# Attention in a fused attention, expert and feed-forward kernel: TensorE's work of a pair grouped by array rows, and the last queries' maxima from a 128-row tile of high parts

### What does this kernel compute?

```python
# q, k, v: (4, 8, 576, 64)
scores = where(causal, -1e9, q @ k.T / 8)
a = softmax(scores)
local = a @ v
q_p = phi(q)                                  # elu + 1
mem_out = (q_p @ M_prev) / (q_p @ z_prev + 1e-6)
attn = g * mem_out + (1 - g) * local          # g = sigmoid(beta), per head
x = attn as (2304, 512)
# top-1 routing to 8 experts: x -> gate_w * (relu(x @ w1[e]) @ w2[e])
# then out = g(x @ w_in) @ w_out, with g the elu
```

### Which lines change?

Three things change in attention. The products over 64 rows of a unit and of a step of the maxima are issued together, and then all their masks and maxima over 128 rows; `weigh_rest` gives up its 64-row matmuls to `tail_of_values`, and the maxima's steps and `weigh_sums` take other places in the order. The last 64 queries' row scores, which were float32 products of 64 queries, come from a tile of 128 queries (448 to 575) of the high parts: keys 320 to 575 in the second step, keys 0 to 319 in the last. VectorE reduces each part and takes the smaller of the two negated maxima; it is subtracted through a selection by the last columns of the identity over 128 rows. The tail of 64 keys is issued before the masks of unit 0, and ScalarE takes its exponential first.

```diff
+        ROW_TILES = (((0, 0, P), (2 * P, 0, 3 * P)), ((P, 0, 2 * P), (S - P, MAIN // 2 + TAIL, S)),
+                     ((3 * P, 0, 4 * P),), ((S - P, 0, MAIN // 2 + TAIL),))
+        BLOCKS = (((0, 0, MAIN, 0),), ((0, MAIN, S, 0), (1, P, S, TAIL)), ((2, 2 * P, S, 0), (3, 3 * P, S, S - 2 * P)))
...
-                    sp.wait_ge(u_done, (pair - 2) * UNITS + 2)
+                    sp.wait_ge(u_done, (pair - 2) * UNITS + 1)
...
-            def row_scores(b, m, tiles):
+            def row_products(b, m, tiles):
...
+                for first, low, high in tiles:
                     for h in range(2):
+                        nc.tensor.matmul(ps[:, B_MAX + h, at:at + high - low], qhi[half(h), r, first:first + P],
+                                         khi[half(h), r, low:high], start=at == 0, stop=False)
+                    at += high - low
+
+            def row_masks(tiles):
+
+                ends = [at + high - low for at, (first, low, high) in places(tiles) if high == first + P]
+                for end in ends:
                     for h in range(2):
+                        mm = nc.tensor.matmul(ps[:, B_MAX + h, end - P:end], identb[:], negtri[:],
+                                              start=False, stop=end == ends[-1])
                 mm.then_inc(s_done, 1)
 
-            def row_scores_tail(b, m):
+            def tail_front(b, m):
 
                 r = m % 2
+                (first, low, high), = ROW_TILES[STEPS - 1]
                 for h in range(2):
-                    nc.tensor.matmul(ps[half(h), B_MAX, :], qraw[half(h), r, MAIN:S], kraw[half(h), r, 0:MAIN],
-                                     start=True, stop=True)
-                for h in range(2):
-                    nc.tensor.matmul(ps[half(h), B_MAX + 1, 0:TAIL], qraw[half(h), r, MAIN:S],
-                                     kraw[half(h), r, MAIN:S], start=True, stop=False)
-                for h in range(2):
-                    mm = nc.tensor.matmul(ps[half(h), B_MAX + 1, 0:TAIL], identb[half(h), half(h)],
-                                          negtri[half(h), half(h)], start=False, stop=True)
+                    mm = nc.tensor.matmul(ps[:, B_MAX + h, 0:high - low], qhi[half(h), r, first:first + P],
+                                          khi[half(h), r, low:high], start=True, stop=True)
                 mm.then_inc(s_done, 1)
...
+            def unit_products(b, m, u, prev):
...
+                for j, first, last, at in BLOCKS[u]:
+                    keys = slice(P * j, P * j + P)
+                    for n, (k, q) in enumerate(((khi, qhi), (klo, qhi), (khi, qlo))):
+                        for h in range(2):
+                            nc.tensor.matmul(banks[:, h, at:at + last - first], k[half(h), r, keys],
+                                             q[half(h), r, first:last], start=n == 0 and at == 0, stop=False)
+
+            def unit_masks(b, m, u):
+
+                pair, r = b * PB + m, m % 2
+                banks = unit_banks(m, u)
+                pe.wait_ge(max_done, pair * STEPS + STEPS)
+                for j, first, last, at in BLOCKS[u]:
+                    if last == S:
+                        for h in range(2):
+                            mm = nc.tensor.matmul(banks[:, h, at + MAIN - first:at + S - first],
+                                                  negmax[:, r, QT - 1, h:h + 1].to_broadcast([P, P]),
+                                                  identb[:, P - TAIL:P], start=False, stop=False)
+                for j, first, last, at in BLOCKS[u]:
+                    if first == P * j:
+                        for h in range(2):
+                            mask_keys(banks[:, h, at:at + P], slice(0, P), False)
+                    for i in range(first // P, min(last, MAIN) // P):
+                        for h in range(2):
+                            mm = nc.tensor.matmul(banks[:, h, at + P * i - first:at + P * i - first + P],
+                                                  negmax[:, r, i, h:h + 1].to_broadcast([P, P]),
+                                                  identb[:], start=False,
+                                                  stop=P * i + P == MAIN and (j, first, last, at) == BLOCKS[u][-1])
                 mm.then_inc(u_done, 1)
...
+            def tail_of_values(b, m):
+
+                r = m % 2
                 for h in range(2):
                     nc.tensor.matmul(ps[half(h), B_REST, MAIN - FRONT:S - FRONT], vtail[half(h), r, :],
                                      tailT[half(h), r, :], start=False, stop=True)
+                pe.wait_ge(front_copied, b * PB + m + 1)
+                for h in range(2):
+                    nc.tensor.matmul(ps[GROUP * h:GROUP * h + GROUP, B_FRONT, 2 * P:2 * P + TAIL],
+                                     onesf[half(h), :], tailT[half(h), r, :], start=True, stop=False)
...
-                unit(b, m, 0, prev)
-                unit_tail(b, m, prev)
-                if older:
-                    weigh_front(*last)
+                unit_products(b, m, 0, prev)
                 if behind:
                     if prev and m == 3:
                         pe.wait_ge(rank_copied, b)
                     maxima(b, m + 1, 0)
-                unit(b, m, 1, prev)
+                unit_tail(b, m, prev)
+                unit_masks(b, m, 0)
+                if behind:
+                    maxima_masks(0)
+                if older:
+                    weigh_front(*last)
+
+                unit_products(b, m, 1, prev)
+                if behind:
+                    maxima(b, m + 1, 1)
+                unit_masks(b, m, 1)
+                if behind:
+                    maxima_masks(1)
                 if older:
                     weigh_rest(*last, True)
+                    tail_of_values(*last)
+
                 if behind:
-                    maxima(b, m + 1, 1)
+                    maxima(b, m + 1, 2)
+                unit_products(b, m, 2, prev)
+                if behind:
+                    maxima_masks(2)
+                unit_masks(b, m, 2)
                 if older:
                     weigh_sums(*last, True)
-                if behind:
-                    maxima(b, m + 1, 2)
-                unit(b, m, 2, prev)
+
                 if behind:
                     maxima(b, m + 1, 3)
                 if older:
                     rows_of_front(*last)
+
                 if behind:
                     memory(b, m + 1, prev and m == 2)
...
+                part = ps[:, B_MAX, BANK - 2:BANK]
+                for at, (first, low, high) in places(ROW_TILES[step]):
+                    into = most[:, first // P, :] if first < S - P else tail_most[:] if low else part
+                    ins = nc.vector.tensor_reduce(into, ps[:, B_MAX:B_MAX + 2, at:at + high - low], AX_X,
+                                                  ALU.max, negate=True)
                 if step == STEPS - 1:
...
+                    link(ins)
+                    ins = nc.vector.tensor_tensor(most[:, QT - 1, :], tail_most[:], part, ALU.min)
                 ins.then_inc(max_done, 1)
```

More of the change, by code:

```diff
@@ L125, in gated_attention_moe_ffn @@
             denom = sb(p1, "denom", [P, 2, 2, QT])
+            tail_most = sb(p1, "tail_most", [P, 2])
             rinv = sb(p1, "rinv", [P, 2, QT])
@@ L244, in half, with places @@
             return slice(HD * h, HD * h + HD)
+        def places(tiles):
+            at = 0
+            for first, low, high in tiles:
+                yield at, (first, low, high)
+                at += high - low
         def unit_banks(m, u):
@@ L506, in _ @@
         def _(pe):
-            def mask_rows(out, at):
-                nc.tensor.matmul(out, identb[at, at], negtri[at, at], start=False, stop=True)
             def mask_keys(out, at, stop):
                 return nc.tensor.matmul(out, negtri[at, at], identb[at, at], start=False, stop=stop)
-            def row_scores(b, m, tiles):
+            def row_products(b, m, tiles):
                 r, at = m % 2, 0
-                for i in tiles:
-                    keys = P * (i + 1)
+                for first, low, high in tiles:
@@ L518, in row_scores @@
                     for h in range(2):
-                        nc.tensor.matmul(ps[:, B_MAX + h, at:at + keys], qhi[half(h), r, P * i:P * i + P],
-                                         khi[half(h), r, 0:keys], start=True, stop=False)
+                        nc.tensor.matmul(ps[:, B_MAX + h, at:at + high - low], qhi[half(h), r, first:first + P],
+                                         khi[half(h), r, low:high], start=at == 0, stop=False)
+                    at += high - low
+            def row_masks(tiles):
+                ends = [at + high - low for at, (first, low, high) in places(tiles) if high == first + P]
+                for end in ends:
@@ L521, in row_scores @@
                     for h in range(2):
-                        mm = nc.tensor.matmul(ps[:, B_MAX + h, at + P * i:at + keys], identb[:], negtri[:],
```

(80 more changed lines are left out.)

### What did one profiled run look like?

How to read it: one execution, slowest core, us unless ns; L and a number is a source line. 1 busy time by engine, 2 the same in 40 slices (tenths; PEclk the granted TensorE clock), 3 DMA queues, 4 the chain that set the end, 5 groups by cost and what they waited for, 6 DMA issues and landing times.

```text
span 1096.2 us, 19204 instructions
## 1 busy us (share of the span) xinstructions
PE 1033.8 (94%) x6683; PEld 839.3 (77%) x6684; DVE 519.8 (47%) x933; ACT 363.2 (33%) x597; POOL 272.7 (25%) x163
## 2 busy tenths in 40 slices
PE   7999999999986998999899878999999999999998
PEld 3667667666675786887688756999989999899997
DVE  5564775874544527324722643343433434244332
ACT  3445344453314225113512532322323222232222
POOL 0444565564523307102600545010100101000000
PEclk9999999998999999999899977999999999999999
DMA  3222252341349517312711534010100101000000
GB/s 91 58 71 81 73 144 65 91 142 31 93 122 308 202 47 266 108 38 94 256 71 38 190 119 132 1 30 29 29 30 0 29 29 29 29 1 1 29 1 29
DMA packets 43080, 88.41 MB, mean 81 GB/s; under 512 B 13968, under 2 KB 13968, under 8 KB 43024
## 3 DMA queue, kind: packets, MB, share of 16 engines
q1 hardware_dynamic: 33216, 65.35, 18.9%
q10 hardware_dynamic: 6768, 12.32, 3.3%
q0 software_dynamic: 3040, 9.96, 3.1%
HBM read 67.68 MB, written 19.94 MB: 80 GB/s over the span
## 4 chain that ended last, share of the span: by engine, by line
PE 86%; DVE 4%; issue 3%; DMA 2%; ACTq 2%; ACT 2%; POOL 1%; SPq 1%; DVEq 0%; POOLq 0%
PE ps L937 19%; PE ps L950 18%; PE ps L889 11%; PE ps L866 10%; PE ps L561 5%; PE ps L645 2%; PE ps L656 2%; PE ps L519 2%; PE ps L632 2%; PE ps L725 2%; PE ps L569 2%; PE ps L531 1%; PE ps L875 1%; PE ps L511 1%; PE ps L522 1%
## 5 line engine op out<-in xcount | busy, mean ns | idle before, releaser
L937 PE MATMUL ps<-th,wparts 128*128 128x384 f32 x768 | 198.5, 339 | 4.5 <-ACT orow L1194 3.0
L950 PE MATMUL ps<-wparts,gh 128*128 128x512 f32 x576 | 179.4, 392 | 0.0
L937 PEld LDWEIGHTS ps<-th,wparts 128*128 128x128 f32 x768 | 142.3, 190 | 12.9 <-issue 3.9
L866 PE MATMUL ps<-wparts,xh 128*128 x368 | 121.3, 412 | 15.2 <-DVE xl L1474 12.2
L937 PE MATMUL ps<-tl,wparts 128*128 128x384 f32 x384 | 130.3, 339 | 0.0
L889 PE MATMUL ps<-wparts,hh 128*128 x352 | 113.2, 403 | 7.8 <-issue 4.4
L950 PEld LDWEIGHTS ps<-wparts,gh 128*128 128x128 f32 x576 | 106.6, 188 | 18.3
L1560 DVE TENSOR_SCALAR act_g<-act_g 128x384 f32<-128x384 f32 x96 | 34.5, 359 | 169.0 <-ACT act_g L1183 169.0
L950 PE MATMUL ps<-wparts,gl 128*128 128x512 f32 x288 | 113.7, 395 | 0.0
L437 POOL TENSOR_TENSOR wparts<-stage,wparts 128x1024 fp32r<-128x1024 f32 x32 | 87.9, 2763 | 102.1 <-ACT wparts L1000 100.3
L1183 ACT ACTIVATE act_g<-ps 128x384 f32<-128x384 f32 x96 | 47.2, 492 | 180.3 <-PE ps L937 179.7
(11 more groups left out here) (223 smaller groups left out, 1644.8 us busy)
## 6 DMA issues: line engine op xcount, KB each, us to landing
stage<-weights SPq DMA_DIRECT2D x52, 512.0 KB, 4.4
stage_first<-weights SPq DMA_DIRECT2D x28, 512.0 KB, 5.0
xs<-x_sorted ACTq DMA_DIRECT2D x24, 256.0 KB, 2.7
y_slots<-yrow ACTq DMA_DIRECT2D x23, 256.0 KB, 2.1
kraw<-kT SPq DMA_DIRECT2D x16, 288.0 KB, 2.9
qraw<-qT SPq DMA_DIRECT2D x16, 288.0 KB, 3.8
out<-orow SPq DMA_DIRECT2D x18, 256.0 KB, 2.1
vbuf<-v_main SPq DMA_DIRECT2D x16, 256.0 KB, 2.5
```

Source lines behind the costliest of these rows:

```text
L866: mm = nc.tensor.matmul(ps[:, half, :], x[:, c, :], wparts[:, at], start=c == 0 and x is xh and part == 0, stop=c == DC - 1 and x is xl)
L937: mm = nc.tensor.matmul(ps[:, H_B[f % 2], 0:GN], wparts[:, at:at + P], x[:, r, c, :], start=c == 0 and x is th and part == 0, stop=c == DC ...
L950: mm = nc.tensor.matmul(ps[:, j, :], x[:, f % RING, P * j:P * j + P], wparts[:, at:at + D], start=f == 0 and x is gh and part == 0, stop=f ...
```

### What were the times without the change?

| | |
|---|---|
| measured, median of 3 | 1094.16 us |
| profiled execution | 1097.95 us, span 1096.2 us |
| granted TensorE clock, mean | 0.98 |
| PE busy, whole span | 1033.8 us (94%) |
| DVE, ACT, POOL busy | 519.8, 363.2, 272.7 us |
| 46 to 440 us: PE busy | 368.07 of 394.00 us |
| 46 to 440 us: DVE busy | 229.63 of 394.00 us |

### What happened to the run time?

Slower: a run takes 2.2% more time than it did.

The changed kernel takes 1119.3 us, the median of 4 runs (1115.87 to 1122.58), against 1094.55 us: a ratio of 1.0222, 95% interval 1.0192 to 1.0252. It is slower by 25 us, where 12 us less were forecast.

What follows compares the result with a forecast made beforehand. TensorE was taken to bound attention. Net savings of 0.7 us in 11 ordinary pairs (7.7) and 1.4 us in three routing pairs (4.2) sum to 11.9 us, giving 1082.5 us, range 1074 to 1090.

Steps and rivals of the forecast that it cites:

- the extra reduction in the routing pairs: VectorE's added reducing in the three routing pairs, charged at 0.3 us against what those pairs save.
- The tile's gain on TensorE: Last 64 queries' float32 scores, 1.01 us and 0.11 for masks, become 576 columns, about 0.35 us: 0.8 us less.
- The three routing pairs: Keep the old distances, lose eight changes and the float32 scores, less 0.3 us: 1.4 us each, 4.2 us in all.
- The wait for the memory part: Early first maxima need banks that VectorE's memory part reads: about 1.0 us of TensorE waiting in an ordinary pair.
- Changes between 64 and 128 rows: TensorE in an ordinary pair: 24 changes become 10, about 0.11 us each, 1.5 us saved.
- The wait for ScalarE's copies: Front rows now follow the sums after only 0.25 us of work, so TensorE waits some 0.6 us.
- The strongest case named for the other side: VectorE runs late, the two new waits grow to 2.8 us a pair, giving 1100 us; chance of slower 0.06.

### Why was the prediction wrong?

**The main cause is VectorE's chain of maxima, which the 128-row tile lengthens, and which the prediction treated as spare.** It charged 0.3 us for the extra reduction in the routing pairs and nothing in the ordinary ones. Of the 25 us, 20 come with the tile (1119.30 us with it, 1099.69 without). The tile put alone into the kernel before gives 1116.25 us for 1094; with its two reductions cut to 16 columns a head, and all of its matmuls kept, the same kernel takes 1097.23 us. Per pair one reduction of 0.76 us becomes two, of 0.68 and 0.82 us, and a minimum of 0.16 us. In the tightest place of an ordinary pair TensorE has only the 0.9 us of the sums to do between two steps of the maxima. So with the tile alone it waits 0.48 and 0.31 us in an ordinary pair, and 0.57, 0.56 and 1.27 us one after the other at the end of a routing pair.

**The clock was left out.** The prediction counted a wait of TensorE at its own length. At waits of this kind the granted clock falls from 1.0 to 0.50: in the changed kernel 10 times in attention, 61 us at half speed, where the kernel before had one fall and 7 us. With the tile alone, dummy matmuls in the waits removed all four falls, 31 us at half speed, and 12 us of time (1116.25 to 1104.38). The Trainium skill, "TensorE: Matmul & The Clock Gate", Terms, prices time at the lower level by the share of pulses lost, here one half; an estimate by that for the 31 us is 15 us, and the measured 12 is somewhat less.

**The tile's gain on TensorE was put somewhat too high, and the waits took more than all of it.** It was put at 0.8 us a pair, float32 scores of 1.12 us against 0.35. In the changed order the tile saves 0.6 us a pair net of waits (14.80 us without it, 14.19 with it and with the key sums held back), but the kernel is 20 us slower with it than without (1119.30 for 1099.69). In the old order, where it adds two changes of row count, it saves 0.13 us net of waits, and 0.36 us with the short reductions, when no wait is left in the pair. The three routing pairs, forecast to gain 1.4 us each, took 0.35 us more each (22.0 for 21.65): the waits at their end grew from 0.56 and 0.95 us to 0.58, 0.56 and 1.28.

**The wait for the memory part was mis-sized, 1.0 us forecast and 2.06 measured.** It is the wait of the early first maxima for the banks that VectorE's memory part still reads. Its duration was read from a pair in which GpSimd ran nothing beside VectorE's multiply of 10 elements, which took 0.17 us there. In the changed kernel GpSimd's key sums have begun, and the multiply takes 1.61 us. With the key sums held back it took 0.17 us again and the wait was 1.09. The trace before already had the long form: the multiply took about 0.70 us in six pairs and 2.81 us in one, just ahead of the pair that the prediction counted as almost all matmuls. There TensorE waited 0.69 us for the step of VectorE that follows it, and the pair took 16.81 us for 15.93:

```profile
222.09 2.81 DVE L1312 TENSOR_TENSOR rinv<-denom,gbuf 128x10 f32<-128x10 f32 x1
```

```profile
225.55 0.33 PE L613 MATMUL ps<-qraw,kraw 64*64 64x64 f32 x4 [0.69 <-DVE memx L1317]
```

The Trainium skill, "SBUF — State Buffer", "SBUF: two separate sides", says that a VectorE operation with two SBUF inputs and a GpSimd one that reads SBUF share a port pair under an exclusive lock; the trace agrees, as the multiply of 1.61 us ends 0.04 us behind GpSimd's operation. The new order, in which the early first maxima make this wait, is a true loss: without the tile it costs 12 us over grouping alone (1099.69 for 1087.42). How much of the 12 is this one place is not shown apart.

**What held.** Changes between 64 and 128 rows cost TensorE time: grouping alone, in the old order, takes an ordinary pair from 15.93 to 15.37 us, 0.09 us for each of the 6 changes saved, against 0.11 forecast, and the kernel to 1087.42 us. The wait for ScalarE's copies appeared, 0.36 us for 0.6. The strongest case named for the other side, that VectorE would run late, was the right one in kind, but was given little weight and no clock, and its 1100 us was 19 us short.

Of the 25 us, going from kernel to kernel, grouping is -8, the order +12 and the tile +20. How the last two divide between waits and falls of the clock is not measured. An estimate by what the dummy matmuls gave with the tile alone (12 us for 31 at half speed) puts the falls at some 7 us of the order's 12 (24 us at half speed for 7) and some 14 of the tile's 20 (61 for 24). Dummy matmuls in the memory wait of the changed kernel took a pair from 18.1 to 16.6 us, but the whole kernel only from 1119.3 to 1115.1, since they were also too many where the wait was short.

### What carries over to other kernels?

When work is taken from the busiest engine, follow the chain that comes back to it (here scores, reduction, next scores in the same banks) and compare each link with the work that lies between, in the tightest place of the kernel and not only in the common one. A wait of a microsecond or two on TensorE can cost most of its own length again through the clock (here a wait of 2.06 us cost 1.5 us more in its pair), so count waits in a row, and ask of each step of a combined change what it brings alone: here the plain part was a gain of 0.8% and the other two undid it. Read a short operation's duration in every pair of the trace and beside each state of its neighbours, not in one pair.

### What did the runs show of the hardware?

- Waits of 0.56 and 0.95 us in a row at the end of a routing pair left the clock at 1.0 in two of three places in the kernel before; with the tile alone, 0.57, 0.56 and 1.27 us brought it to 0.50 in all three. Single waits of 1.86 to 2.64 us in the changed kernel's ordinary pairs did so five times of six, waits of 1.07 and 1.19 us did not; without the tile, waits of 1.08 to 1.45 us did so three times of nine.
- After a fall in the changed kernel the clock stayed at 0.50 for between 3.4 and 10.2 us, though TensorE was busy for most of that time.
- Dummy matmuls that fill the waits keep the clock: with the tile alone the mean over attention is 1.00 with them, 0.95 without.
- A VectorE multiply of 10 elements took 0.17 us with no GpSimd addition beside it, and 0.65 to 1.61 us when GpSimd's long addition had begun before it. Where the addition began shortly behind it, it took 2.81 us in the kernel before and 2.51 us in the changed one.
